# Attention values of two units of 128 queries in one product of 256 moving columns

### Which function is being tuned?

```python
k_p = k.reshape(B, H, Sp, 8, D).mean(axis=3)      # 576 keys -> 72
v_p = v.reshape(B, H, Sp, 8, D).mean(axis=3)
scores = scale * np.matmul(q, k_p.transpose(0, 1, 3, 2))
scores = scores - np.max(scores, axis=-1, keepdims=True)
attn = np.exp(scores)
attn = attn / (np.sum(attn, axis=-1, keepdims=True) + 1e-09)
x = np.matmul(attn, v_p)                          # then heads are joined: 4608 x 512
h = x @ w_in1;  x = (h - np.tanh(h)) @ w_out1
h = x @ w_in2;  out = (h * np.cos(h)) @ w_out2
```

### What does the change do?

The values of the units 0 and 1, and of 2 and 3, become one product whose moving operand has 256 columns, at the end of the odd unit's third chunk; unit 4 (64 columns) stays as it was. The turned probabilities of a pair wait in the first 1280 words of `x_raw`. The staged result of even units lies behind them, that of odd units and of unit 4 in the arena. ScalarE stages both units of a pair one after the other, in chunks 6 and 12. The scores of an odd unit wait for the copy of the turned probabilities instead of the staging. The store of unit 0 is issued behind one load of queries and one of values. The first batch element, ahead of the tiles, is left as it was.

```diff
-        x_stage = sets[0][:, NKEY + 2 * BLOCKS * P:NKEY + 2 * BLOCKS * P + KB * P]
+        x_words = x_raw[:, :, :].rearrange("p a b -> p (a b)")
+        pair_t = x_words[:, 0:2 * BLOCKS * P].rearrange("p (u c) -> p u c", u=2)
+        x_stage = [x_words[:, 2 * BLOCKS * P:2 * BLOCKS * P + KB * P],
+                   sets[0][:, NKEY + 2 * BLOCKS * P:NKEY + 2 * BLOCKS * P + KB * P]]
+        def products(b, u):
+            if isinstance(b, int) and b == 0:
+                return u + 1
+            return UNITS + (HALF + 1) * (b - 1) + u // 2 + 1
+        def stage(u):
+            return x_stage[1 if u % 2 or u == UNITS - 1 else 0]
 # SyncE, a tile's transfers
-                    store_x(b, 0)
                     load_q(b, 3)
                     if prep:
                         load_kv(b + 1, 3)
+                    store_x(b, 0)
                     store_x(b, 1)
 # TensorE, scores
-                if not isinstance(m, int) or m > KB:
+                if not (isinstance(b, int) and b == 0) and u % 2 == 1:
+                    pe.wait_ge(turned_copied, m)
+                elif not isinstance(m, int) or m > KB:
                     pe.wait_ge(x_staged, staged(b, u - 1))
 # TensorE
+            def pair_values(b, u):
+                pe.wait_ge(turned_copied, UNITS * b + u + 1)
+                pe.wait_ge(vx_ready, b + 1)
+                pe.sem_inc(pv_begun, 1)
+                for lo in (0, HALF):
+                    for w, block in ((v_main, None), (v_rest, SIDE)):
+                        for a in range(2):
+                            rows = slice(a * MAIN, (a + 1) * MAIN)
+                            for i in range(lo, lo + HALF):
+                                at, blk = a * 512 + i // 2 * 2 * P, i if block is None else block
+                                last = pe.matmul(att_ps[0][i % 2 * DH:(i % 2 + 1) * DH, at:at + 2 * P], w[rows, i, :],
+                                                 pair_t[rows, :, blk * P:(blk + 1) * P],
+                                                 start=block is None, stop=block is not None)
+                last.then_inc(pv_done, 1)
-                    if attend and c % 3 == 2:
-                        values(b, u)
+                    if attend and c % 3 == 2 and u % 2 == 1:
+                        pair_values(b, u)
+                    if attend and c == CH - 2:
+                        values(b, UNITS - 1)
 # ScalarE
-            def stage_x(b, u, s=0):
-                n = PAIRS * FRESH[u]
-                act.wait_ge(pv_done, UNITS * b + u + 1)
+            def stage_x(b, u):
+                act.wait_ge(pv_done, products(b, u))
                 if u == 0:
                     act.wait_ge(x_stored[0], 16 * stored(b - 1, UNITS - 1))
-                elif not (isinstance(b, int) and b == 0):
-                    act.wait_ge(x_stored[(u - 1) % 2], 16 * stored(b, u - 1))
-                act.copy(x_stage[:, 0:n].rearrange("p (a c) -> p a c", a=2), of_pairs(s, FRESH[u])
+                elif u in (2, 3):
+                    act.wait_ge(x_stored[u % 2], 16 * stored(b, u - 2))
+                elif u == UNITS - 1 and not (isinstance(b, int) and b == 0):
+                    act.wait_ge(x_stored[1], 16 * stored(b, u - 1))
+                if u == UNITS - 1:
+                    src = of_pairs(0, FRESH[u]).rearrange("p a (j s) -> p a j s", j=HALF)
+                else:
+                    src = att_ps[0].rearrange("p (a j v s) -> p v a j s", a=2, j=HALF, v=2)[:, u % 2, :, :, :]
+                act.copy(stage(u)[:, 0:PAIRS * FRESH[u]].rearrange("p (a j s) -> p a j s", a=2, j=HALF), src
                          ).then_inc(x_staged, 1)
-                    if attend and c % 3 == 0 and c > 0:
+                    if attend and c in (6, 12):
+                        stage_x(b, u - 2)
+                        stage_x(b, u - 1)
+                    if attend and c == CH - 1:
                         stage_x(b, u - 1)
                     if attend and c % 3 == 2:
-                        copy_turned(m)
+                        copy_turned(m, 0, u % 2 if u < UNITS - 1 else None)
```

More of the change, by code:

```diff
@@ L354, in store_x @@
                 sp.dma_start(x_t.rearrange("(j p) s -> p j s", p=P)[:, :, bass.ds(SEQ * b + u * P, n)],
-                             x_stage[:, 0:PAIRS * n].rearrange("p (j s) -> p j s", j=PAIRS)
+                             stage(u)[:, 0:PAIRS * n].rearrange("p (j s) -> p j s", j=PAIRS)
                              ).then_inc(x_stored[u % 2], 16)
@@ L485, in spread_out @@
                 pool.wait_ge(kx_ready, b)
-                pool.wait_ge(pv_done, UNITS * b)
+                pool.wait_ge(pv_done, products(b - 1, UNITS - 1))
                 pool.tensor_tensor(v_main[:, :, :], v_sum, ones[:, :, :].broadcast_to([P, SIDE, DH]), ALU.mult
@@ L748, in exps, with copy_turned @@
                 last.then_inc(exp_done, 1)
-            def copy_turned(m, s=0):
+            def copy_turned(m, s=0, slot=None):
                 act.wait_ge(turned, m + 1)
-                act.copy(probs_t[s].rearrange("p i s -> p (i s)"), att_ps[s][:, 0:BLOCKS * P]
-                         ).then_inc(turned_copied, 1)
-            def stage_x(b, u, s=0):
-                n = PAIRS * FRESH[u]
-                act.wait_ge(pv_done, UNITS * b + u + 1)
+                dst = probs_t[s].rearrange("p i s -> p (i s)") if slot is None else pair_t[:, slot, :]
+                act.copy(dst, att_ps[s][:, 0:BLOCKS * P]).then_inc(turned_copied, 1)
+            def stage_x(b, u):
+                act.wait_ge(pv_done, products(b, u))
                 if u == 0:
                     act.wait_ge(x_stored[0], 16 * stored(b - 1, UNITS - 1))
-                elif not (isinstance(b, int) and b == 0):
-                    act.wait_ge(x_stored[(u - 1) % 2], 16 * stored(b, u - 1))
-                act.copy(x_stage[:, 0:n].rearrange("p (a c) -> p a c", a=2), of_pairs(s, FRESH[u])
+                elif u in (2, 3):
[7 more added lines that the diff above has]
+                act.copy(stage(u)[:, 0:PAIRS * FRESH[u]].rearrange("p (a j s) -> p a j s", a=2, j=HALF), src
                          ).then_inc(x_staged, 1)
@@ L824, in _ @@
             chunk1(0, 1)
-            stage_x(0, 4, 0)
+            stage_x(0, 4)
             body(0, 0, 0, attend=True, first=True)
```

### What did one profiled run look like?

How to read it: one execution, slowest core, us unless ns; L and a number is a source line. 1 busy time by engine, 2 the same in 40 slices (tenths; PEclk the granted TensorE clock), 3 DMA queues, 4 the chain that set the end, 5 groups by cost and what they waited for, 6 DMA issues and landing times.

```text
span 1716.8 us, 27407 instructions
## 1 busy us (share of the span) xinstructions
PE 1691.8 (99%) x9698; PEld 1380.9 (80%) x9698; DVE 1161.3 (68%) x1981; ACT 886.5 (52%) x2079; POOL 118.6 (7%) x151
## 2 busy tenths in 40 slices
PE   6899999999999999999999999999999999999999
PEld 5678787888878788888888888888888888888887
DVE  6787666666666666665688676766666767676665
ACT  6676666666666666664666343434343434333333
POOL 3301202021120200000000000000000000000000
PEclk8899999999999999999999999999999999999999
DMA  7523113131221312020233010000000010101000
GB/s 200 163 83 105 53 47 109 50 92 34 90 66 46 108 43 61 20 83 1 73 99 106 17 40 10 34 16 25 24 17 32 6 42 0 49 0 49 0 25 25
DMA packets 91803, 92.03 MB, mean 54 GB/s; under 512 B 9824, under 2 KB 61024, under 8 KB 91744
## 3 DMA queue, kind: packets, MB, share of 16 engines
q1 hardware_dynamic: 85696, 86.53, 16.5%
q10 hardware_dynamic: 6048, 4.72, 0.9%
HBM read 63.96 MB, written 27.26 MB: 53 GB/s over the span
## 4 chain that ended last, share of the span: by engine, by line
PE 97%; DVE 1%; DMA 1%; ACT 1%; issue 0%; SPq 0%
PE h_ps L559 46%; PE y_ps L575 46%; PE unit_ps L627 2%; PE unit_ps L601 1%; PE unit_ps L610 1%; DMA v_first<-v 1%; DMA y_stage<-w_out 0%; ACT fourth L745 0%; ACT arena L745 0%; DVE v_main L966 0%; DVE g_lo L856 0%; DVE arena L921 0%; DVE temps L869 0%; ACT arena L752 0%; DVE fourth L924 0%
## 5 line engine op out<-in xcount | busy, mean ns | idle before, releaser
L559 PE MATMUL h_ps<-x_hi,w_in_hi 128*128 128x512 f32 x1152 | 458.2, 398 | 1.4 <-DVE x_lo L929 1.4
L559 PE MATMUL h_ps<-x_lo,w_in_hi 128*128 128x512 f32 x1152 | 450.4, 391 | 0.0
L559 PE MATMUL h_ps<-x_hi,w_in_lo 128*128 128x512 f32 x1152 | 450.2, 391 | 0.0
L559 PEld LDWEIGHTS h_ps<-x_hi,w_in_hi 128*128 128x128 f32 x1152 | 217.0, 188 | 50.4 <-issue 5.0
L559 PEld LDWEIGHTS h_ps<-x_hi,w_in_lo 128*128 128x128 f32 x1152 | 216.9, 188 | 46.5
L559 PEld LDWEIGHTS h_ps<-x_lo,w_in_hi 128*128 128x128 f32 x1152 | 217.1, 188 | 43.0
L729 ACT ACTIVATE temps<-temps 128x512 f32<-128x512 f32 x144 | 91.2, 633 | 286.1 <-DVE temps L894 286.1
L866 DVE TENSOR_TENSOR temps<-temps,h_ps 128x512 f32<-128x512 f32 x144 | 99.1, 688 | 201.4 <-ACT temps L715 201.1
L575 PE MATMUL y_ps<-g_hi,w_out_hi 128*128 128x512 f32 x576 | 230.4, 400 | 0.3 <-DVE g_lo L856 0.3
L575 PE MATMUL y_ps<-g_lo,w_out_hi 128*128 128x512 f32 x576 | 226.4, 393 | 0.0
L575 PE MATMUL y_ps<-g_hi,w_out_lo 128*128 128x512 f32 x576 | 225.3, 391 | 0.0
(11 more groups left out here) (130 smaller groups left out, 2135.5 us busy)
## 6 DMA issues: line engine op xcount, KB each, us to landing
arena<-q_t SPq DMA_DIRECT2D x38, 256.0 KB, 3.3
y_t<-y_stage SPq DMA_DIRECT2D x36, 256.0 KB, 2.3
x_raw<-y_t SPq DMA_DIRECT2D x36, 256.0 KB, 3.8
out<-y_stage SPq DMA_DIRECT2D x36, 256.0 KB, 2.1
arena<-k_t SPq DMA_DIRECT2D x15, 576.0 KB, 3.9
x_raw<-x_t SPq DMA_DIRECT2D x32, 256.0 KB, 3.7
arena<-v SPq DMA_DIRECT2D x28, 256.0 KB, 3.9
x_t<-arena SPq DMA_DIRECT2D x28, 256.0 KB, 2.4
```

What stands on the lines that cost most here:

```text
L559: last = pe.matmul(h_ps[:, c % 2, :], w[:, c, k, :], x[:, k, :], start=(k == 0 and i == 0), stop=(k == KB - 1 and i == 2))
```

### How fast was the old version?

| | |
|---|---|
| time, median of 3 runs | 1717.59 us (1714.77 to 1719.0) |
| the profiled execution, own time | 1718.59 us |
| its span | 1716.8 us |
| TensorE matmuls (PE), busy | 1691.8 us, 99% |
| TensorE weight loads (PEld), busy | 1380.9 us, 80% |
| VectorE (DVE), busy | 1161.3 us, 68% |
| ScalarE (ACT), busy | 886.5 us, 52% |
| GpSimd (POOL), busy | 118.6 us, 7% |
| mean granted TensorE clock | 0.991 of full speed |

### What was predicted before the run?

The prediction took the kernel to be bound by TensorE. Removing 14 breaks at 0.43 us each saves 6.0 us, with nothing else on that path, giving 1711.5 us, range 1708 to 1716.

### Faster or slower?

Run time stayed within half a per cent, down by 0.34%.

With the change the kernel took 1709.79 us (median of 10 runs, 1708.9 to 1712.77) against 1716.02 us before (10 runs, 1712.33 to 1719.0). The ratio is 0.9966, with a 95% interval of 0.9958 to 0.9975: faster by 0.34%, and the interval reaches from 0.25% to 0.42%; the two medians differ by 6.2 us.

The account below looks back on a forecast made before the run.

Parts of the forecast that it names:

- TensorE sets the time where the change acts: Whole kernel: TensorE's matmuls make up 97% of the chain that ended last; ScalarE and transfers matter only if late.
- The columns keep their price when 128 become 256: Values products on TensorE: 128 columns cost 0.80 us, and 256 in one product should take twice the time of 128.
- The fixed price of a break is 0.43 us, and 14 x 0.43 = 6.0 us: TensorE's stream around values: 1.69 - 0.46 - 0.80 = 0.43 us per break; two of five removed per batch element, seven tiles.
- Staging two results at once, and x coming later, cost nothing: ScalarE's second staging, some 0.6 us, fits its 2.28 us wait; next tile's x, some 1.5 us later, is covered.
- The way to a slower kernel: Late pair of stores holds loads of x: two or three us waiting per tile, about 1726 us; chance of slower 0.04.
- The doubt about 0.3%: Whole kernel's gain lies close to 0.3%: chances 0.61 faster, 0.35 within 0.3%, 0.04 slower.

### Why was the prediction right?

The main cause: each time values stand between two runs of 128x128 products, TensorE's stream is held up by about 0.4 us beside the time of the columns, and the change has 14 such breaks fewer (two in each of seven tiles). A tile took 99.80 us instead of 100.70, which is 6.3 us in seven. The time fell from 1716.02 to 1709.79 us, 0.9966 (0.9958 to 0.9975), by 6.2 us; a fall of 6.0 us to 1711.5 us was forecast, with a range of 1708 to 1716 us. Of the 1.7 us between 1711.5 and 1709.79, 1.6 us are the starting point: the forecast went by 1717.59 us, the median of three runs.

1. *TensorE sets the time where the change acts.* Right: it makes up 97% of the chain that ended last, before and after, and a tile became shorter by what its hold-ups lost (0.78 of 0.90 us) and by the slower steps behind them. A hold-up is the time from the product ahead of the values to the second one behind them, less two plain steps of 0.23 us.

2. *The columns keep their price when 128 become 256.* Right, nearly: the hold-up is 0.83 us for 64 columns in both kernels, 1.24 us for a unit of 128 and 2.09 us for a pair of 256. So the first 64 columns more cost 0.41 us and the next 128 cost 0.85 us, 0.03 us more than in proportion. With the pair's product cut again into two of 128 columns that stand directly behind each other, the hold-up was 2.11 us and the kernel took 1710.83 us. The width of 256 columns is worth 0.02 us in each pair; what counts is that the two units stand together.

3. *The fixed price of a break is 0.43 us, and 14 x 0.43 = 6.0 us.* Right in size. From the hold-ups it is 2 x 1.24 - 2.09 = 0.39 us, 5.5 us in all, and the steps behind a break, which the sum left out, bring the other 0.1 us in each tile. So the sum took the price 0.5 us too high in all and left out 0.8 us of slower steps; that the two nearly cancel is luck. With the two products of 128 columns set half a chunk apart, and all else as changed, the kernel took 1717.06 us, 0.9998 of the kernel before (0.9989 to 1.0007): the whole gain was lost with the two breaks. With 14 products of 64x64 and 16 columns added to the changed kernel, each held the stream up by 0.42 us and a tile grew by 0.88 us. The forecast counts five breaks per batch element, those of the values. Scores and turned probabilities make ten more, with stretches of 1.32 and 1.01 us from the product ahead to the second one behind; the change left them as they were.

4. *Staging two results at once, and x coming later, cost nothing.* Right. The timeline of ScalarE in the changed kernel, behind a pair, and the split of x in one tile (least, median and greatest duration in ns, first and last start):

```profile
289.97 0.59 ACT L801 COPY x_raw<-unit_ps 128x512 f32<-128x512 f32 x1 [2.09 <-PE unit_ps L658]
290.45 0.59 ACT L801 COPY arena<-unit_ps 128x512 f32<-128x512 f32 x1
292.84 0.60 ACT L740 ACTIVATE temps<-h_ps 128x512 f32<-128x512 f32 x1 [1.79 <-PE h_ps L572]
```

```profile
L893 DVE TENSOR_TENSOR x_lo<-x_raw,x_hi x4: 683/683/685, 337.8 to 339.6; 128x512 fp32r<-128x512 f32 x4
```

ScalarE still waits 1.79 us for TensorE after the second copy (2.28 us before the change), so the copy took 0.5 us out of a wait. The loads of x are issued 4.5 us behind the end of the values of unit 3 (327.65 to 332.14) instead of 3.5 us (333.54 to 337.06), 1.0 us later where 1.5 us was estimated. But the last split still starts 7.0 us ahead of the next tile's second product (339.6 and 346.65, against 345.5 and 352.54 before), so the delay of the loads moved nothing; no engine waited for any of the 68 splits of that line, before or after. The way to a slower kernel, waiting for x, did not happen.

5. *The doubt about 0.3%.* The gain of 0.34% lies as close to 0.3% as was forecast, and its interval covers it; the runs don't settle on which side it is.

The Trainium skill ("TensorEngine Tiling (Array Packing)", Key Properties) states that changing the tiling mode, not merely the tile, drains TensorE. The runs fit that and give a price to it. One product of 16 columns was added twice in each of the seven tiles, once with a weight tile of 64x64 and once with one of 128x128. Between 128x128 products, a product of a 64x64 tile has its weight load begin together with its matmul, 0.32 us behind the start of the product ahead (275.32 to 275.64), while the weights of a 128x128 tile begin to load 0.23 us ahead of their matmul (273.72 to 273.95). The bare break cost 0.44 us a piece with the one and 0.27 us with the other. If the difference is the drain, it is 0.2 us, less than half of the price; a drain as such stands in no row.

### What carries over to other kernels?

Where one engine runs all the time, the small pieces of other work in its stream are priced by the start of the product ahead and of the second product behind, at two sizes: the difference gives the price per column, and what is left is the price of breaking in. If that is large, put small pieces of one shape directly behind each other; whether they are fused into wider instructions matters little here. Then check with both forms, together and apart, since a change that fuses work moves buffers, copies and stores as well.

### What did the runs show that was not expected?

A single product of 16 columns in the shape of its neighbours, 128x128, cost 0.27 us in a stream whose own step is 0.23 us with 512 columns. A small piece of work is not cheap for having the same shape: it lacks only some 0.2 us of the price. It was plain float32 and left two matmul records where a neighbour leaves one, so how a single record of the neighbours' kind would fare is open. And a break has a tail: the steps behind the pair took 0.24 us instead of 0.23 us for some ten products (290.09 to 290.80 is 0.71 us for three), in sum about 0.1 us per tile for the two breaks that the change removed. What makes these steps longer was not tried.
